# Visiting only the first batch's heads twice, and starting the first layer at slot 22

### Which function is being tuned?

```python
# q, k, v: (4, 8, 576, 64) fp32; tau = 0.02
scores = scale * q @ k.T
scores = where(scores >= max(scores) - tau, scores, -1e9)
attn = exp(scores - max(scores)); attn /= sum(attn) + 1e-9
x = (attn @ v) laid out as (2304 tokens, 512)
x = relu(x @ w_in) ** 2 @ w_out              # first layer, 512 -> 2048 -> 512
h = x @ w2_in                                # second layer, the same sizes
out = (h * tanh(softplus(h))) @ w2_out
```

### What was edited?

The eight heads of the first batch are each visited twice: first with their queries 0 to 255 (four tiles to a pair of heads, 16 in all), then with the other 320 (five tiles to a pair, 20 in all). Keys, queries and values of these heads are therefore loaded and prepared once for each visit. The other batches keep nine tiles to a pair. Only the first 16 tiles are weighed by fp32 matmuls. The first block of the first layer needs only the first visits, and begins at slot 22; its 16 steps are spread over 24 slots, those of the second block over 29 slots from slot 46; from slot 76 on the steps stand where they stood. The weights' slices come every second slot from slot 10. In the twice-visited part keys and queries have two load buffers, and the low part of the queries is computed on VectorE instead of GpSimd. The number of tiles (144) and of steps is the same.

```diff
-PAIRS = BATCH * HEADS // 2
-PER = 9
-TILES = PAIRS * PER
+FIRST = TB1
+REST = SEQ - FIRST
+PAIRS = HEADS // 2
+TWICE = 2 * HEADS
+ROUNDS = (BATCH + 1) * PAIRS
+VISITS = 2 * ROUNDS
+def part_of(k):
+    return min(k // PAIRS, 2)
+def tiles_in(k):
+    return (4, 5, 9)[part_of(k)]
+MIXED = (None, 2, 4)
...
-WHOLE_TILES = HEADS // 2 * PER
-WHOLE_CHUNKS = HEADS * 2
+WHOLE_TILES = 4 * PAIRS
+WHOLE_CHUNKS = 2 * PAIRS
-CHUNK_AT = [(1, 0, 256), (MIXED, 0, 320), (6, 64, 320), (8, 0, 256)]
+CHUNK_AT = [[(1, 0, FIRST), (3, 0, FIRST)], [(2, 0, REST), (4, HD, REST)],
+            [(1, 0, 256), (4, 0, 320), (6, 64, 320), (8, 0, 256)]]
...
-BEGIN = [40, 58, 76, 94, 112, 130, 147, 163, 179]
-BESIDE = 6
-STEP_AT = {BEGIN[b] + f + (f // 8 if b < BESIDE else 0): (b, f) for b in range(NB1) for f in range(FT)}
+BEGIN = [22, 46, 76, 94, 112, 130, 147, 163, 179]
+SLOTS_OF = [24, 29, 18, 18, 18, 17, 16, 16, 16]
+STEP_AT = {BEGIN[b] + f * SLOTS_OF[b] // FT: (b, f) for b in range(NB1) for f in range(FT)}
...
-        KEYS_AT = {PER * (h // 2) + (0 if h % 2 else -4): h for h in range(1, BATCH * HEADS)}
+        KEYS_AT = {START[v // 2] - (1 if v % 2 else 3): v for v in range(2, TWICE)}
+        KEYS_AT.update({START[v // 2] + (0 if v % 2 else -4): v for v in range(TWICE, VISITS)})
...
-        WEIGHTS_AT = {3 * f + 1 + (1 if f >= Y_ONLY else 0): f for f in range(FT)}
+        WEIGHTS_AT = {2 * f + 10: f for f in range(FT)}
...
-        SPLIT_AT.update({PER * t + 15: (0, t) for t in range(DT - 1)})
+        SPLIT_AT.update({4 * t + 10: (0, t) for t in range(DT - 1)})
         SPLIT_AT[BEGIN[0] - 1] = (0, DT - 1)
-        READ_AT = {BEGIN[b + 1] + (0 if b + 1 < BESIDE else 1): b for b in range(NB1 - 1)}
+        READ_AT = {LAST_AT[b] + LAG2: b for b in range(NB1)}
...
             load_qk(0)
             sp.dma_start(tau1[:, :], tau[0:1, 0:1].to_broadcast([P, 1])).then_inc(tau_loaded, 16)
+            load_qk(1)
             load_v(0)
+            load_qk(2)
+            load_v(1)
+            load_qk(3)
             load_weights(0)
-            load_qk(1)
             load_weights(1)
-            load_v(1)
...
+            pool.wait_ge(k_ready, 1)
+            split_keys(1)
             for s in range(SLOTS):
...
-                if s in QUERIES_AT:
+                if s in QUERIES_AT and QUERIES_AT[s] >= TWICE:
                     split_queries(QUERIES_AT[s], s)
...
             high_keys(0)
-            act.wait_ge(q_clear, 2)
+            act.wait_ge(q_clear, 3)
             high_queries(0)
+            high_keys(1)
+            high_queries(1)
...
+            def low_queries(v):
+                dve.wait_ge(q_high, v + 1)
+                q = q_split[HD:P, v % 2, query_columns(v)]
+                dve.tensor_tensor(q, q_raw[buffer_of(v)][HD:P, 0:queries_of(v)], q.bitcast(F32), ALU.subtract
+                                  ).then_inc(q_ready, 1)
...
+                if s in QUERIES_AT and QUERIES_AT[s] < TWICE:
+                    low_queries(QUERIES_AT[s])
```

More of the change, by code:

```diff
@@ L18, with head_of, queries_of, buffer_of @@
 SCALE = HD ** -0.5
-PAIRS = BATCH * HEADS // 2
-PER = 9
-TILES = PAIRS * PER
-MIXED = 4
+TB1 = 256
+FIRST = TB1
[8 more added lines that the diff above has]
+    return (4, 5, 9)[part_of(k)]
+START = [sum(tiles_in(e) for e in range(k)) for k in range(ROUNDS)]
+TILES = START[-1] + tiles_in(ROUNDS - 1)
+PLACE = [(k, j) for k in range(ROUNDS) for j in range(tiles_in(k))]
+MIXED = (None, 2, 4)
+SECOND_HEAD = (2, 2, 4)
+def head_of(v):
+    return v if v < HEADS else v - HEADS
+def queries_of(v):
+    return (FIRST, REST, SEQ)[part_of(v // 2)]
+def buffer_of(v):
+    return v % 2 if v < TWICE else 0
+def loads_of(v):
+    return sum(buffer_of(e) == buffer_of(v) for e in range(v + 1))
 LAG = 3
 PRING = 4
-WHOLE_TILES = HEADS // 2 * PER
-WHOLE_CHUNKS = HEADS * 2
-CHUNK_AT = [(1, 0, 256), (MIXED, 0, 320), (6, 64, 320), (8, 0, 256)]
-COLUMN = [0, 128, 0, 128, 256, 64, 192, 0, 128]
-TB1 = 256
+WHOLE_TILES = 4 * PAIRS
+WHOLE_CHUNKS = 2 * PAIRS
+CHUNK_AT = [[(1, 0, FIRST), (3, 0, FIRST)], [(2, 0, REST), (4, HD, REST)],
+            [(1, 0, 256), (4, 0, 320), (6, 64, 320), (8, 0, 256)]]
+COLUMN = [[0, 128, 0, 128], [0, 128, 256, 64, 192], [0, 128, 0, 128, 256, 64, 192, 0, 128]]
+ROUND_OF = [k for k in range(ROUNDS) for _ in CHUNK_AT[part_of(k)]]
+CHUNKS = len(ROUND_OF)
+FIRST_CHUNK = [ROUND_OF.index(k) for k in range(ROUNDS)]
+def visit_of(c):
+    return c if c < TWICE else TWICE + (c - TWICE) // 2
+def place_of(c):
+    k = ROUND_OF[c]
+    last, at, w = CHUNK_AT[part_of(k)][c - FIRST_CHUNK[k]]
+    return START[k] + last, at, w
 NB1 = TOK // TB1
@@ L76, in chunk_ended @@
     if 0 <= n < TILES:
-        for c in range(4):
-            if CHUNK_AT[c][0] == n % PER:
-                return 4 * (n // PER) + c
+        k, j = PLACE[n]
+        for u, (last, _, _) in enumerate(CHUNK_AT[part_of(k)]):
+            if last == j:
+                return FIRST_CHUNK[k] + u
     return None
@@ L116, in chunks_before @@
     last = (b + 1) * TB1 - 1
-    pair = last // SEQ * DT + t
-    return 4 * pair + (3 if last % SEQ < 256 else 4)
+    if last < SEQ:
+        return (0 if last < FIRST else HEADS) + 2 * t + 2
+    return FIRST_CHUNK[(last // SEQ + 1) * PAIRS + t] + (3 if last % SEQ < 256 else 4)
 def stores_of(c):
-    return 2 if c % 4 == 2 else 1
+    return 2 if c >= TWICE and c % 4 == 2 else 1
 def stored_up_to(c, parity):
@@ L148, in attention_and_layers @@
         x_raw = sb("x_raw", [P, DT, TB1])
+        with nc.sbuf_tensor("x_first_half", [P, DT, TB1], F32), \
+                nc.sbuf_tensor("second_raw", [P, SEQ + REST], F32) as second_raw:
+            pass
         x_hi = sb("x_hi", [P, 2, DT, TB1], F32R)
@@ L182, in attention_and_layers @@
         ident = early("ident", [P, P])
[L183 to L188, removed]
+        rows = early("rows", [P, 5 * PRING + 1])
+        neg_top, thresh, row_sum, flat, inv_sum = (rows[:, e * PRING:(e + 1) * PRING] for e in range(5))
+        tau1 = rows[:, 5 * PRING:]
         attention.close()
@@ L357, in load_qk @@
                     rows = slice(half * HD, (half + 1) * HD)
[L358 to L367, removed]
+                    sp.dma_start(k_raw[u][rows, :], kT[h * HD:(h + 1) * HD, :]).then_inc(k_loaded[u], 16)
@@ new lines, in load_qk, with load_v @@
+                    if v > 0:
+                        sp.dma_start(q_raw[u][rows, 0:w], qT[h * HD:(h + 1) * HD, at:at + w]
+                                     ).then_inc(q_loaded[u], 16)
+            def load_v(c):
+                if 2 <= c < WHOLE_CHUNKS + 2:
+                    sp.wait_ge(out_ready, c - 1)
+                if c >= WHOLE_CHUNKS + 2:
+                    sp.wait_ge(v_ready, c - 1 - WHOLE_CHUNKS)
+                h = head_of(c)
+                sp.dma_start(v_raw[:, c % 2, 0:QT - 1, :],
@@ L378, in store @@
                 o = o_sum[:, c % 2, :]
-                if h < HEADS and c % 2 == 0:
+                if c < WHOLE_CHUNKS:
                     begin = x_raw[h % 2 * HD:(h % 2 + 1) * HD, h // 2, :]
@@ L571, in copy, with high_keys, high_queries, high_values @@
                 return act.activation(o, i, ACT.Copy)
[L573 to L585, removed]
+            def high_keys(v):
+                act.wait_ge(k_loaded[buffer_of(v)], 32 * loads_of(v))
+                if v >= 2:
+                    before = part_of(v // 2 - 1)
+                    act.wait_ge(scores_ready, START[v // 2] if v % 2 else
+                                START[v // 2 - 1] + SECOND_HEAD[before] + (before > 0))
+                copy(k_hi[:, v % 2, :], k_raw[buffer_of(v)][:, :]).then_inc(k_high, 1)
+            def high_queries(v):
+                act.wait_ge(q_loaded[buffer_of(v)], 32 * loads_of(v))
+                copy(q_split[:, v % 2, query_columns(v)], q_raw[buffer_of(v)][:, 0:queries_of(v)]
+                     ).then_inc(q_high, 1)
+            def high_values(v):
+                act.wait_ge(v_loaded[v % 2], 32 * (v // 2 + 1))
+                if v == WHOLE_CHUNKS:
                     act.wait_ge(v_clear, 2)
[L587 to L589 removed]
+                if v >= WHOLE_CHUNKS + 2:
+                    act.wait_ge(out_ready, max(c for c in range(CHUNKS) if visit_of(c) == v - 2) + 1)
+                copy(v_split[:, v % 2, :, 0:HD], v_raw[:, v % 2, 0:QT, :]).then_inc(v_high, 1)
             def high_weights(f):
@@ L654, in high_x @@
                 if b == 0:
-                    act.wait_ge(stored[0], stored_up_to(4 * t + 3, 0))
+                    for parity in range(2):
+                        act.wait_ge(stored[parity], stored_up_to(2 * t + 2, parity))
                 else:
                     act.wait_ge(x_loaded[t], 16 * b)
+                if b == 1:
+                    act.wait_ge(k_ready, TWICE)
+                    act.wait_ge(q_ready, TWICE)
                 if b >= 2:
@@ L969, in weigh @@
             def weigh(c):
-                last, at, w = CHUNK_AT[c % 4]
+                last, at, w = place_of(c)
```

(7 more changed lines are left out.)

156 lines of the change are left out of this document (81 added, 75 removed).

### Where does the old version spend its time?

How to read it: one execution, slowest core, us unless ns; L and a number is a source line. 1 busy time by engine, 2 the same in 40 slices (tenths; PEclk the granted TensorE clock), 3 DMA queues, 4 the chain that set the end, 5 groups by cost and what they waited for, 6 DMA issues and landing times.

```text
span 1141.0 us, 21010 instructions
## 1 busy us (share of the span) xinstructions
PE 1102.5 (97%) x7472; PEld 1037.4 (91%) x7472; DVE 762.2 (67%) x1977; ACT 644.6 (56%) x1230; POOL 584.5 (51%) x657
## 2 busy tenths in 40 slices
PE   5988999999999999999999999899999999999998
PEld 4776899999999999999999999888999999999997
DVE  5777677677677677776721014678787877878775
ACT  5777666666556566656533336555555555555554
POOL 5888886766766676677544445322222222222222
PEclk9999999999999999999999999999999999999999
DMA  5453322122212222121010204310101001010000
GB/s 148 134 151 103 102 67 66 53 75 58 61 51 64 55 66 63 49 65 54 22 48 15 88 2 148 121 55 1 56 1 56 1 1 56 1 56 1 29 1 28
DMA packets 72969, 64.81 MB, mean 57 GB/s; under 512 B 26016, under 2 KB 58272, under 8 KB 72864
## 3 DMA queue, kind: packets, MB, share of 16 engines
q1 hardware_dynamic: 67952, 58.45, 18.0%
q10 hardware_dynamic: 4912, 5.01, 1.3%
HBM read 49.28 MB, written 13.63 MB: 55 GB/s over the span
## 4 chain that ended last, share of the span: by engine, by line
PE 85%; DVE 6%; ACT 4%; issue 2%; POOL 1%; DMA 1%; SPq 0%; POOLq 0%; ACTq 0%; DVEq 0%
PE acc L131 8%; PE acc L132 8%; PE acc L133 8%; PE hidden L131 7%; PE hidden L133 7%; PE hidden L132 7%; PE pT L947 6%; PE outs L976 3%; PE outs L977 3%; PE scores L131 3%; PE scores L133 3%; PE scores L132 3%; PE pT L133 3%; PE pT L131 3%; PE pT L132 3%; PE scores L936 3%
## 5 line engine op out<-in xcount | busy, mean ns | idle before, releaser
L540 POOL TENSOR_TENSOR g_lo<-g,g_hi 128x384 fp32r<-128x384 f32 x96 | 97.7, 1017 | 309.3 <-ACT g_hi L571 309.3
L514 POOL TENSOR_SCALAR probs<-probs,inv_sum,flat 128x576 f32<-128x576 f32 x144 | 120.6, 839 | 126.0 <-DVE inv_sum L793 125.6
L131 PE MATMUL hidden<-x_hi,w_hi 128*128 128x256 f32 x576 | 170.6, 296 | 2.4 <-DVE x_lo L818 1.6
L131 PE MATMUL acc<-g_hi,w_hi 128*128 128x256 f32 x576 | 163.9, 285 | 0.2 <-POOL g_lo L535 0.2
L132 PE MATMUL acc<-g_lo,w_hi 128*128 128x256 f32 x576 | 162.9, 283 | 0.0
L133 PE MATMUL acc<-g_hi,w_lo 128*128 128x256 f32 x576 | 162.7, 283 | 0.0
L133 PE MATMUL hidden<-x_hi,w_lo 128*128 128x256 f32 x576 | 162.6, 282 | 0.0
L132 PE MATMUL hidden<-x_lo,w_hi 128*128 128x256 f32 x576 | 162.4, 282 | 0.0
L757 DVE TENSOR_SCALAR_CACHE_REDUCE s_neg<-scores 128x576 f32<-128x576 f32 x126 | 94.9, 754 | 69.9 <-PE scores L937 69.9
L530 POOL TENSOR_TENSOR rg<-rg 128x256 f32<-128x256 f32 x144 | 100.9, 701 | 78.6 <-ACT rg L645 77.6
L571 ACT ACTIVATE pt_hi<-pT 128x640 fp32r<-128x640 f32 x108 | 76.2, 705 | 69.0 <-PE pT L947 65.3
(11 more groups left out here) (116 smaller groups left out, 3077.4 us busy)
## 6 DMA issues: line engine op xcount, KB each, us to landing
k_raw<-kT SPq DMA_DIRECT2D x64, 144.0 KB, 2.9
q_raw<-qT SPq DMA_DIRECT2D x62, 144.0 KB, 3.0
y<-w_in SPq DMA_DIRECT2D x26, 256.0 KB, 2.8
y<-w_out SPq DMA_DIRECT2D x26, 256.0 KB, 3.2
x<-y ACTq DMA_DIRECT2D x9, 512.0 KB, 2.9
x_raw<-x SPq DMA_DIRECT2D x6, 768.0 KB, 5.0
out<-y SPq DMA_DIRECT2D x18, 256.0 KB, 2.4
v_raw<-v SPq DMA_DIRECT2D x32, 128.0 KB, 2.7
```

The lines of the kernel that those rows point to most:

```text
L131: pe.matmul(out, a_hi, b_hi, start=first, stop=False, **flags)
L514: pool.tensor_scalar(probs[:, t, :], probs[:, t, :], inv_sum[:, t:t + 1], flat[:, t:t + 1], ALU.mult, ALU.add).then_inc(probs_ready, 1)
L540: pool.tensor_tensor(g2_lo[:, k % GRING, :], g2[:, k % 2, :], g2_hi[:, k % GRING, :].bitcast(F32), ALU.subtract).then_inc(g2_split, 1)
```

### How fast was the old version?

| what | value |
|---|---|
| time, median of 3 | 1143.92 us |
| profiled execution, own time | 1142.87 us |
| profiled execution, span | 1141.0 us |
| PE busy | 1102.5 us (97%) |
| DVE busy | 762.2 us (67%) |
| ACT busy | 644.6 us (56%) |
| POOL busy | 584.5 us (51%) |
| mean granted clock | 0.998 |

### What happened to the run time?

Change in run time: +3.2%.

The changed kernel took 1181.42 us (median of four, 1179.84 to 1181.93) against 1144.14 us: 1.0323 times the time of the kernel before, 95% interval 1.0311 to 1.0336. It is 37 us slower.

The account below looks back on a forecast made before the run. TensorE was taken to bound almost everywhere: -54 us for tiles leaving fp32 weighing, +36 us for 18 slots beside steps, +2 x 3.1 us for two slots, sum -12 us; 6 us given back gives 1138 us, range 1131 to 1145.

Parts of the forecast that it names:

- TensorE bounds it almost everywhere: In attention alone TensorE idles under a tenth; beside the first layer it is 99% busy, so its work sets the time.
- a split tile costs 2.0 us beside steps: Eighteen more slots beside steps add 18 x 2.0 = 36 us of TensorE time, estimated from 2.1 to 1.8 us a tile.
- the price of two slots only: Two more slots with split tiles and no step add 2 x 3.1 us, at the pace of VectorE.
- twenty tiles leave the fp32 form, at 2.7 us each: Twenty tiles go from fp32 weighing to split, 36 x 2.7 us before and 16 x 2.7 after: -54 us.
- GpSimd is near 3.7 us a slot from slot 10 to 40: Weights' low halves every second slot bring GpSimd near TensorE's 3.7 us; 6 us given back, also for VectorE and second visits.
- The strongest counter-case: GpSimd paces slots 10 to 45 at 0.45 us over TensorE's need, 16 us given back, 1148 us; no chance of its own.

### Why was the prediction wrong?

A slot is the part of the program that handles one attention tile; a step is one slice of the first layer, done in the same slot. A tile is weighed either by plain fp32 matmuls (the fp32 form) or with values and probabilities split in a high and a low part (the split form).

**The main cause.** A split attention tile costs VectorE more than the fp32 form, and only a layer step in nearly every slot hides that. In the kernel before, with 18 of its 36 fp32 tiles switched to the split form and no step or visit moved, the time rose from 1145.1 to 1172.5 us: such a tile took 4.04 us of a slot without a layer step, where an fp32 tile took 2.71. All of that loss lay ahead of slot 40; where 16 steps stood in 18 slots, slots 40 to 75 took 156.8 us against 157.1. The changed kernel moves 20 tiles to the split form and thins the layer out to 16 steps in 24 and in 30 slots, and GpSimd, which splits the layer's weights in these slots, becomes the second limit (busy 101.3 of 108.6 us in slots 22 to 45). Slots 22 to 75 took 233.2 us, where the same slots had taken 208.2 before, and slots 16 to 21 took 23.9 instead of 16.6. With work of both engines left out and three smaller edits the changed kernel took 1144.5 us, 37.0 less.

**The step that TensorE bounds it almost everywhere.** This was right of the kernel before (TensorE busy 99% beside the layer) and wrong of the one after: in its slots 22 to 75 TensorE idled 34 of 233 us. TensorE's own work was sized well: at 2.0 us a tile and 2.75 us a step, the middle of my range, slots 22 to 45 need 92 us and slots 46 to 75 need 104, and it was busy 92.6 and 106.2 us. But the slots took 108.6 and 124.6 us. A full profile bar of one engine says what bounds the present mixture of work, not what bounds another.

**The step that a split tile costs 2.0 us beside steps, however few.** This was the step that failed. 2.0 us is TensorE's share of a tile, found where TensorE was the full one. I added it for 18 slots that were to hold fewer steps or none. VectorE's busy time of a tile was known, 3.05 us; I used it as the price of two slots only (3.1 us each, where the six slots 16 to 21 took 3.98), and elsewhere compared it with TensorE's 3.4 us and took the larger as the slot. As busy time it held (91.4 us in the 30 slots from 46 on), but those slots took 4.15 us each, because a slot is a chain: VectorE's order is one list, and it held the row minima, the sum, which waits for TensorE's weighing and ScalarE's copy, the mask, small operations and the low copy. In the kernel with 18 more split tiles VectorE was idle 18 of the 73 us of those 18 slots. Shortening VectorE's list there gave time back each way that was tried: the mask from PSUM, with two score buffers and ahead of the sum in the order, 11.4 us; the low copy cut to 8 columns 16.8 us; the sum moved behind the low copy 14.6 us (some 5 us of it in later blocks). In the changed kernel the cut low copy alone gave only 9.9 us, 7.2 of them in slots 46 to 75 and 1.0 in slots 22 to 45, where GpSimd stayed busy 94%. A second PSUM buffer for the transposes, which only unties TensorE, gave 1.8 us, no measurable gain.

**The step that twenty tiles leave the fp32 form, at 2.7 us each.** The price of the fp32 form was right (2.71 us a tile), but I compared two forms by TensorE's time alone. On VectorE 18 fp32 tiles cost 37.4 us and 18 split tiles 54.6 us, and without steps the slot took 2.71 against 4.04 us, so there the fp32 form is the cheaper one.

**The step that GpSimd is near 3.7 us a slot from slot 10 to 40, and that 6 us pay for it, for VectorE and for the second visits.** The mechanism was right, its size was off. GpSimd was busy 101.3 us in slots 22 to 45, 4.2 us a slot. My own rows said so: 2.9 us a slot beside steps and half of 1.28 + 1.24 us for the weights are 4.15 us. The 3.7 us can only be reached as a mean with slots 10 to 21, which hold no step, and such a mean hides the slots that are over TensorE's need. The smaller rest was in the sizes: in slots 22 to 45 a slice's two halves took 1.39 and 1.46 us in the mean, and keys and values, 1.53 and 1.15 us each, came more often. Leaving out the low half of w_out gave 8.0 us back, 6.6 of them in these slots. The strongest counter-case that I named, GpSimd pacing slots 10 to 45, was a part of the truth; at 1148 us it was 33 us too mild, because it named GpSimd alone.

**The clock.** I did not count it. In slots 16 to 21 of the changed kernel TensorE's granted clock was 0.81 in the mean. In steps of 5 us (the stretch, its length, the busy time of PE, PEld, DVE, ACT and POOL, the granted clock, DMA share and GB/s):

```profile
65.00:70.00 5.00, 2.72 (x19) 2.13 (x17) 3.41 (x9) 3.58 (x7) 5.00 (x5) 1.00 0.12 27
70.00:75.00 5.00, 2.44 (x11) 2.14 (x12) 5.00 (x13) 2.85 (x5) 2.83 (x4) 0.71 0.71 209
75.00:80.00 5.00, 4.00 (x17) 3.64 (x16) 4.84 (x11) 2.54 (x6) 5.00 (x5) 0.50 0.26 60
80.00:85.00 5.00, 5.00 (x35) 5.00 (x34) 3.27 (x11) 3.71 (x7) 2.71 (x3) 0.77 0.77 229
85.00:90.00 5.00, 4.52 (x36) 4.31 (x35) 3.29 (x11) 3.37 (x8) 4.92 (x6) 1.00 0.41 116
```

TensorE was busy 2.72 of 5 us at a clock of 1.00, then the clock fell to 0.50, and it was back at 1.00 after TensorE had been busy throughout 80 to 85 us. With eight extra matmuls a slot added to the kernel with 18 more split tiles, the clock returned from 0.79 to 1.00 and the time fell by 7.3 us. The page "TensorE: Matmul & The Clock Gate" of the Trainium skill (Part 1) says that a clock gate sets TensorE to half its clock according to how busy it has been; the trace agrees: the clock was 0.50 behind the stretch in which TensorE waited most, and 1.00 again behind the full one. So in these slots a first idle time of TensorE cost more than its own length.

**The start and the second visits.** The first 16 tiles took 5.7 us longer, about as much as the 6 us that I had given back for GpSimd, VectorE and the second visits together in the whole kernel. With the steps and weights at their old places but the heads still visited twice, the 16 tiles took 67.1 us against 51.8, so the second visits and the weights' slices crowd each other there. Moving the queries' low part back to GpSimd changed nothing (1181.4 us). What exactly paces these slots was not settled.

**Do the causes add up?** With the sum moved, the second products in the empty slots, two weight buffers, no low half of w_out and 8 columns of low probabilities for tiles 16 to 71, the changed kernel took 1144.5 us, 37.0 us less, where the single gains come to 31.6. So the loss lies in VectorE's and GpSimd's lists and in the thin placing of the steps together; how it divides between them was not measured apart. It also shows the limit of the idea: even with that work left out it only draws level with the kernel before. It is still 7 us behind at tile 76 (283.7 us against 276.6) and makes that up in the later blocks, where the moved sum shortens each block from 78.2 to 77.2 us. The kernel before gains from that move too, and takes 1139.9 us with it.

### What carries over to other kernels?

Before moving work out of the shade of the bounding engine, list each engine's time per slot in the new mixture, with its waits in order, and take the largest; the bounding engine's own share is only a lower bound. If the load of an engine differs from slot to slot, take it for each kind of slot and not as a mean. Ask of every in-order list which instruction in it waits for another engine, and move that one to the end: here one such move gave 0.5% on the kernel before (1139.9 us) and 14.6 us on the kernel with 18 more split tiles. In this kernel the full schedule hid the slow form, and thinned out it showed it.

### What did the runs show of the hardware?

VectorE's mask, whose two large operands both lie in SBUF, took from 0.80 to 1.94 us. In the changed kernel with its steps and weights' slices back at their old slots (1185.7 us), VectorE and then GpSimd:

```profile
124.01 1.60 DVE L843 SCALAR_TENSOR_TENSOR probs<-s_neg,rows,probs 128x576 f32<-128x576 f32 x1
...
130.82 0.80 DVE L843 SCALAR_TENSOR_TENSOR probs<-s_neg,rows,probs 128x576 f32<-128x576 f32 x1
```

```profile
123.59 1.41 POOL L550 TENSOR_TENSOR k_lo<-second_raw,k_hi 128x576 fp32r<-128x576 f32 x1
124.95 1.38 POOL L564 TENSOR_TENSOR v_split<-v_raw,v_split 128x320 fp32r<-128x320 f32 x1
...
129.42 1.26 POOL L578 TENSOR_TENSOR w_lo<-y,w_hi 128x512 fp32r<-128x512 f32 x1
```

The long one began while GpSimd was in a subtraction and ended 0.61 us after that subtraction did; the short one began when GpSimd was idle. The 18 masks of the kernel with 18 more split tiles show it without exception: the nine that began with GpSimd idle took 0.80 to 0.82 us, the eight that began in one of its subtractions took 1.54 to 1.94 us and ended 0.61 or 0.62 us after it, and one beside GpSimd's scaling of the probabilities took 1.04 us. It can go the other way: in the changed kernel a mask that began at 126.22 us, 0.17 us into a subtraction, took 0.80 us, and the subtraction took 1.71 us, where such ones took 1.15 in the mean. Read from PSUM, the mask took 0.81 us in the mean in the same slots, against 1.22 us from SBUF. The page "SBUF — State Buffer" of the Trainium skill (SBUF: two separate sides) says that VectorE with two SBUF inputs and GpSimd take turns at a shared port pair, each for a whole instruction. The rows agree that the mask is held up until the subtraction ends, but 0.61 us were left then and not the 0.80 us of a free mask; the spans of GpSimd are rough, and no run here settles that difference. So GpSimd's splitting of weights, keys and values was paid in part a second time in VectorE's list: 7.5 us in those 18 masks (21.9 us against 18 times 0.80).

Adding matmuls made a kernel faster: 1172.5 to 1165.2 us, while the granted clock of the slots concerned rose from 0.79 to 1.00.
